# Query blocks of one tile issued by GpSimd, and the first turn of the second batch placed ahead of block 0

## What was changed

Four edits, all around block 0.

1. The 16 query blocks of tile (1,1) are issued by GpSimd, in front of its low part n = 7, and have a semaphore of their own, `q_second`. SP doesn't issue them any more. The values of (1,0) and (1,1), which stood in front of n = 7, stand in front of n = 9.
2. SP issues the keys of (1,2) behind the channel weights of group 3, not behind those of group 5.
3. VectorE calls `turn(1, 0)` in group 0 of block 0, in front of the hidden tile, not in group 3 behind it.
4. In block 0, ScalarE's query issues for (1,4) begin at group 8 and not 9, those for (2,0) at 12 and not 13.

```diff
+        q_second = sem("q_second")
@@ SP
                 if g == 2:
                     load_k(1, 1)
-                    load_q(1, 1)
-            load_k(1, 2)
+                if g == 3:
+                    load_k(1, 2)
             load_q(1, 2)
@@ GpSimd
                 if n == WL_TOK + 4:
+                    for z in range(4):
+                        for g in range(PAIRS):
+                            nc.gpsimd.dma_start(*block_of(qn, q_in, 1, 1, z, g)).then_inc(q_second, DMA)
+                if n == WL_TOK + 6:
                     load_v_next(1, 0)
                     load_v_next(1, 1)
@@ ScalarE
-            QUERIES = {False: (2, 7, 11, 15, 19), True: (5, 9, 13, 16, 20)}
+            QUERIES = {False: (2, 7, 11, 15, 19), True: (5, 8, 12, 16, 20)}
@@ VectorE, turn(b, t)
-                    dve.wait_ge(loaded[t], b * (4 * PAIRS * DMA))
+                    if buf is qn and (b, t) == (1, 1):
+                        dve.wait_ge(q_second, 4 * PAIRS * DMA)
+                    else:
+                        loads = b - 1 if buf is qn and t == 1 else b
+                        dve.wait_ge(loaded[t], loads * (4 * PAIRS * DMA))
@@ VectorE, block loop
+                    if j == 0 and g == 0:
+                        turn(1, 0)
                     if kind == "up":
                         hidden(j, f)
-                    if j == 0 and g == 3:
-                        turn(1, 0)
```

## What the kernel has to compute

```python
# 1. attention inside chunks of 64 tokens
scores = (q_c @ k_c.T) / sqrt(64); attn = softmax(scores)   # sum + 1e-9
x = attn @ v_c                       # -> (8, 576, 512)
# 2. a mixer: over tokens, then over channels
h = relu(x.T @ w_tok1) @ w_tok2      # 576 -> 256 -> 576
u = x + h.T
x2 = u + relu(u @ w_ch1) @ w_ch2     # 512 -> 1536 -> 512
# 3. a gated unit
h = relu(x2 @ w_in); u, v = halves of h         # 512 -> 2 x 512
v = normalise(v); v = w_spatial @ v + b_spatial # over tokens
out = (u * v) @ w_out
```

## Where the time went without the edit

| | |
|---|---|
| median of three executions | 1265.05 us |
| profiled execution, its time | 1264.3 us |
| its span in the profile | 1262.5 us |
| TensorE, matmuls | 1236.5 us, 98% of the span |
| VectorE | 523.9 us, 41% |
| ScalarE | 332.8 us, 26% |
| GpSimd | 189.9 us, 15% |
| DMA issues of key blocks by SP, 16 KB each | 448, 1.9 us to land |

### Its profile

One profiled execution on the slowest core, in us unless ns is written; L12 is line 12 of the kernel. 1 busy time (PEld: TensorE's weight loads), 2 busy tenths in 40 slices (PEclk: granted clock), 3 DMA queues, 4 the chain that ended last, 5 costly groups with the idle time before them and its releaser, 6 DMA issues.

```text
span 1262.5 us, 20722 instructions
## 1 busy us (share of the span) xinstructions
PE 1236.5 (98%) x8385; PEld 1060.5 (84%) x8385; DVE 523.9 (41%) x1079; ACT 332.8 (26%) x647; POOL 189.9 (15%) x217
## 2 busy tenths in 40 slices
PE   6979999999999999999999999999999999999998
PEld 5867888888888888888888888889988998998997
DVE  5354245344344343353352221144643561562451
ACT  4432122122122122121122121123332442432422
POOL 4561212111111111111110141012000000000000
PEclk9989999999999999999999999999999999999999
DMA  9443124123123223223210131030210201121001
GB/s 226 130 97 61 29 62 73 41 45 64 45 44 62 50 45 55 53 45 52 52 33 1 34 119 66 1 109 1 76 67 9 76 35 41 30 80 42 1 9 67
DMA packets 191168, 70.34 MB, mean 56 GB/s; under 512 B 165665, under 2 KB 175521, under 8 KB 191073
## 3 DMA queue, kind: packets, MB, share of 16 engines
q1 hardware_dynamic: 136544, 53.94, 16.6%
q0 software_dynamic: 4608, 9.45, 3.1%
q10 hardware_dynamic: 49920, 5.63, 2.9%
HBM read 50.05 MB, written 18.87 MB: 55 GB/s over the span
## 4 chain that ended last, share of the span: by engine, by line
PE 95%; SPq 2%; DVE 1%; DMA 1%; ACT 0%; issue 0%; POOL 0%; ACTq 0%
PE acc L1219 23%; PE hid L1204 23%; PE acc L1077 15%; PE hid L1077 9%; PE side L1077 9%; PE side L1086 3%; PE side L1119 2%; PE side L1105 2%; PE side L1163 2%; PE side L1147 1%; PE side L1112 1%; PE side L1152 1%; SPq L470 1%; DMA k_pro<-in_k 1%; PE hid L1086 1%; PE side L1115 0%
## 5 line engine op out<-in xcount | busy, mean ns | idle before, releaser
L880 DVE SCALAR_TENSOR_TENSOR hidl<-hid,hidh 128x512 fp32r<-128x512 f32 x108 | 74.5, 689 | 257.9 <-ACT hidh L697 257.9
L1219 PE MATMUL acc<-hidh,w2h 128*128 128x512 f32 x432 | 174.5, 404 | 0.0
L1219 PE MATMUL acc<-hidh,w2l 128*128 128x512 f32 x432 | 169.4, 392 | 0.0
L1219 PE MATMUL acc<-hidl,w2h 128*128 128x512 f32 x432 | 169.1, 391 | 0.0
L697 ACT ACTIVATE hidh<-hid 128x512 fp32r<-128x512 f32 x108 | 64.6, 598 | 297.3 <-PE hid L1204 295.3
L594 POOL DMA_DIRECT2D vn<-in_v x126 | 76.8, 617 | 344.0 <-PE side L1163 324.2
L1204 PE MATMUL hid<-uh_a,w1h 128*128 128x512 f32 x240 | 96.5, 402 | 0.0
L1219 PEld LDWEIGHTS acc<-hidh,w2l 128*128 128x128 f32 x432 | 81.4, 188 | 17.9
L1219 PEld LDWEIGHTS acc<-hidh,w2h 128*128 128x128 f32 x432 | 81.6, 189 | 17.0
L1219 PEld LDWEIGHTS acc<-hidl,w2h 128*128 128x128 f32 x432 | 81.7, 189 | 15.2
L1204 PE MATMUL hid<-uh_a,w1l 128*128 128x512 f32 x240 | 94.2, 392 | 0.0
(11 more groups left out here) (292 smaller groups left out, 2713.5 us busy)
## 6 DMA issues: line engine op xcount, KB each, us to landing
x2l_raw<-x_scratch SPq DMA_DIRECT2D x32, 256.0 KB, 5.0
out<-out_tile SPq DMA_DIRECT2D x32, 256.0 KB, 2.0
vn<-in_v POOLq DMA_DIRECT2D x126, 64.0 KB, 2.5
kn<-in_k SPq DMA_DIRECT2D x448, 16.0 KB, 1.9
qn<-in_q ACTq DMA_DIRECT2D x300, 16.0 KB, 1.9
w1l_raw<-in_moe_w_ch SPq DMA_DIRECT2D x6, 512.0 KB, 6.9
w2l_raw<-in_moe_w_ch SPq DMA_DIRECT2D x6, 512.0 KB, 7.8
qn<-in_q SPq DMA_DIRECT2D x148, 16.0 KB, 2.0
```

The lines of the kernel that those rows point to most:

```text
L880: return nc.vector.scalar_tensor_tensor(lo, src, 0.0, hi.bitcast(F32), op0=ALU.max, op1=ALU.subtract)
L1219: last = nc.tensor.matmul(acc[:, c, :], w, x, start=(f == 0 and e == 0), stop=(f == KF - 1 and e == len(ops) - 1))
```

## Forecast, written ahead of the run

TensorE, busy 1236.5 of 1262.5 us, bounds the kernel; only its idle or lower-clock stretches can give. 4.7 + 1.1 + 4.2 + 0.15 = 10.2 us less, predicted 1254.8, range 1250.9 to 1258.0.

## Measured

The edit saved 0.63% of the run time.

The changed kernel took 1257.14 us (median of four runs, 1256.09 to 1258.24), the kernel before 1265.01 us beside it: ratio 0.9937, 95% interval 0.9925 to 0.9949, or 7.9 us less. Forecast were 10.2 us less and 1254.8; the range, 1250.9 to 1258.0, holds the time.

What follows compares the result with a forecast made beforehand.

Steps and rivals of the forecast that it cites:

- stall A: TensorE's 7.50 us idle in front of PT of tile (1,1); 4.7 us to be won, range 4.4 to 6.1.
- its clock: Lower TensorE clock behind PT(1,1), costing 2.1 us; remaining idle would cost 1.0 (0 to 1.9), so 1.1 come back.
- stall B: TensorE's 2.52 us idle in front of PT of tile (1,4), plus 1.7 for the clock; all 4.2 us go.
- the gap ahead of SC(1,0): TensorE's wait in front of SC(1,0), 0.50 us behind the product ahead of it; 0.15 us gained.
- rivals 1 and 4: Rival 1, and one in which later values make PV late by 1 to 3 us: 1256.5, chance 0.09.
- the end of the third (78.0): Third of four gapless GpSimd low parts from 70.9; VectorE's TENSOR_SCALAR waits for its end, the product until 80.9.
- the hold-off: VectorE's TENSOR_SCALAR and product in front of PT(1,1) held off by GpSimd's low parts: 1.3 + 1.9 = 3.2 us before.
- The queues: GpSimd's sixteen issues at 0.61 us end at 59.3; queries (1,2) land by 75.0; values have 0.7 us cover at PV(1,0).
- Rival 3: GpSimd's issue of many short rows is dearer; slower than before from 1.6 us each, 1270 at 1.9 us; chance 0.05.
- the slow case (68.5): SP's queries (1,2), issued from 59.2, end at 68.5 and not 66.8 if as slow as keys (1,2) were, 9.3 us.
- The turn: VectorE's first turn (0.70 + 0.71) moves into a 2.04 us idle in front of hidden 0, without delaying it.
- Rival 1: VectorE's two instructions fall between GpSimd's and are not held off: 13.7 us won, 1251.4; chance 0.14.

Runs made afterwards that it cites:

- The two waiting kernels: Changed kernel with GpSimd's low part n=12 waiting for n=11: 1252.37 us; on that, n=12 waiting for the normalisation of (1,1), values (1,0) before n=7: 1251.41 us.
- self-waiting kernel: Changed kernel with one wait more: GpSimd's low part n=12 waits until its own n=11 is done; 1252.37 us, ratio 0.9900.
- the one with the other form: Changed kernel with VectorE's TENSOR_SCALAR replaced by a SCALAR_TENSOR_TENSOR of the same value, two inputs in SBUF; 1256.74 us, ratio 0.9933.
- values split: Changed kernel with values (1,0) issued in front of low part n=7 and values (1,1) between n=11 and n=12; 1258.57 us, ratio 0.9952.

## Afterwards

### Why the prediction was right, and where its size was off

**Sum.** Between the two profiled executions: stall A 2.0 (7.50 to 5.46), its clock 0.5 (5.28 to 1.11 + 3.66 = 4.77), stall B 4.1 (2.52, and 0.53 + 4.42 to 0.39 + 2.97), the gap ahead of SC(1,0) 0.15; together 6.8. Block 0 began 0.35 later: the low part of hidden 0 stands at 49.30, not 48.95. That leaves 6.4 to 6.5, and 6.4 were measured. Forecast were 4.7, 1.1, 4.2 and 0.15.

**Luck.** The forecast proper, given as 1252.4 to 1256, was missed. The range held 1257.14 because it was widened for the clock's ends and for rivals 1 and 4, not for what happened.

**The step that failed** is "So the TENSOR_SCALAR waits for the end of the third (78.0)". The prediction let VectorE in at the first boundary between two low parts. It was passed over there and got in one low part later, at 80.7; the product then met n = 13 and ended at 83.8, not 80.9. The term of stall A was 2.0, not 4.7, and outside its stated 4.4 to 6.1. The change took away a DMA wait of 4.69 us, and the hold-off grew from 3.2 to 3.8 + 2.1 = 5.9 us. The rows of before could not tell: there the one TENSOR_SCALAR that waited was let in at the first boundary it met. I took that single case for a rule, and "4.4 to 6.1" had no end for two boundaries; nor is its 4.4 worked out from anything. The kernel with the values back in front of n = 7 shows a wait through three low parts. The two waiting kernels show that with a gap of 0.51 us all but 0.99 of the idle time in front of PT(1,1) goes, and with GpSimd held until the normalisation is done all of it.

The Trainium skill, "SBUF — State Buffer", section "Who interferes with whom", says of VectorE in a two-port mode that whichever of the two engines issues first has the shared ports for its whole instruction and the other is blocked, and that an instruction with two inputs in SBUF contends with a GpSimd instruction that reads SBUF. The long rows agree (2.80 of the product, ended by n = 13), and so does 2.74 for a low part that came behind the product. That the waiting engine can be passed over by the other's next instruction rests on the rows here alone, the 4.00 and the 6.19.

**The clock.** The forecast took 1.0 of cost for 2.8 us of idle. The idle time was 5.46 and the cost 4.77 - 3.21 = 1.56, within the stated 0 to 1.9. The size follows from the failed step.

**Stall B** went as forecast: 4.1 between the profiles. Undoing edit 4 alone costs 3.4.

**The queues.** The sixteen issues on GpSimd took 8.69 us, 0.54 each, from 49.92; forecast 0.61 and 49.6. Rival 3 needed 1.6. Queries (1,2) ran from 60.5 to 68.7: 1.3 us later than forecast and in 8.16 us, between the 7.60 and the 9.3 given, so they ended with the slow case (68.5). Their wait went. The values ran from 66.4 to 71.2, and PV(1,0) had no wait; the 0.7 us of cover were thin, as the execution with edit 4 undone shows, with 0.77 us of wait.

**The turn.** It fell into the idle time ahead of hidden 0 (0.83 us of it are left), which was not delayed. The 0.15 ahead of SC(1,0) came.

**The rivals.** Rival 1 had 1251.4 for the change without hold-off: the kernel in which GpSimd waits for the normalisation took 1251.41. That is close by the medians, and within 0.3 us by the profiles. That the changed kernel fell on the other side of the forecast is the one thing that none of the rivals held: a longer hold-off.

**What each edit is worth** depends on the rest. In the changed kernel, edits 1 to 3 bring some 0.9 us on top of edit 4 (1258.21 to 1257.29), and the intervals (0.9930 to 0.9959 and 0.9929 to 0.9953) don't tell that from nothing. Edit 4 alone came out level with all four, since it frees VectorE by accident. With GpSimd out of the way, undoing edit 1 costs 5.4.

**Open:** what decides at which boundary VectorE gets in. Where GpSimd had a gap it always got in: 0.51 us in the self-waiting kernel, and 0.22 to 0.27 ahead of n = 13 in the changed kernel, its repeat and the one with the other form. Where the records show no gap it went either way. The TENSOR_SCALAR got in between n = 13 and 14 (before) and n = 12 and 13 (values split), and didn't between n = 11 and 12 (after), or n = 8, 9 and 10 (values back). The product got in between n = 13 and 14 of the changed kernel.

### What to carry to other kernels

When a late transfer is removed, ask what the freed instruction will now run beside; here more than half of the DMA wait that went (2.7 of 4.7 us) was paid again to GpSimd. Where the other engine has a row of back-to-back instructions that exclude it, price the whole row, not the next boundary, or let the other engine wait on the critical piece: one wait was worth 4.9 us. Don't add up the worths of edits measured alone, since one may hide or uncover another's stall.

### What the hardware showed unexpectedly

- A VectorE instruction of 0.17 us waited through as many as three successive GpSimd instructions (6.19 us), passed over at two boundaries between them. A gap of 0.51 us, made by GpSimd waiting for its own last completion, was enough to let it in; four DMA issues of GpSimd (2.45 us) in that place were not, while beside eight others the same instruction took 0.31 us.
- Edit 4 alone, two numbers in ScalarE's list, won some 3 us more than its own stall, by making low parts late.
- The runs of the first two kernels in which GpSimd waits spread by 0.8 and 0.3 us, those of the changed kernel by 4.5 and of the one with the other form by 6.0. But others with such a wait spread by 0.5 to 3.0, so the cause isn't shown.
